# Half tiles of V loaded through GpSimd's DMA queue instead of SyncE's

## What was changed

The loads of `half_values` move from SyncE's program to GpSimd's. A unit's half tiles come in three parts (the four sink partitions; two parts of the other 64 partitions) instead of five, and count on a semaphore of their own, on which the product with V waits in addition. The first two units' half tiles are issued by GpSimd after it has made the bands and the identity; those of each later unit follow the widening copy and the weight work of every sixth step. SyncE keeps `raw` and `values`.

```diff
-    RAW_LANDED, V_LANDED = 16 * len(RAW_PARTS), 16 * 7
+    RAW_LANDED, V_LANDED = 16 * len(RAW_PARTS), 16 * 2
...
+        halves_loaded = [sem(f"halves_loaded{b}") for b in range(2)]
...
                 for lo in range(0, NB, NB // 2):
                     part = slice(lo, lo + NB // 2)
                     sp.dma_start(values[n % 2][:, part, :], blocks[:, part, :]).then_inc(v_loaded[n % 2], 16)
-                sp.dma_start(half_values[n % 2][HALF:TAIL, :, :], halves[HALF:TAIL, :, :]).then_inc(v_loaded[n % 2], 16)
-                for lo in range(0, 2 * NB, NB // 2):
-                    part = slice(lo, lo + NB // 2)
-                    sp.dma_start(half_values[n % 2][0:HALF, part, :], halves[0:HALF, part, :]).then_inc(v_loaded[n % 2], 16)
...
+            def load_halves(n):
+                if n > 1:
+                    pool.wait_ge(out_ready, NB // 2 * (n - 1))
+                b, pair = unit(n)
+                halves = v_halves[b, pair, :, :].rearrange("p (n d) -> p n d", n=2 * NB)
+                pool.dma_start(half_values[n % 2][HALF:TAIL, :, :], halves[HALF:TAIL, :, :]).then_inc(halves_loaded[n % 2], 16)
+                for lo in (0, NB):
+                    part = slice(lo, lo + NB)
+                    pool.dma_start(half_values[n % 2][0:HALF, part, :], halves[0:HALF, part, :]).then_inc(halves_loaded[n % 2], 16)
+
+            def loads_and_weights(it, s):
+                first_weights(it, s)
+                n, rest = divmod(it * BODY + s + 1, NB)
+                if rest == 0 and 2 <= n < UNITS:
+                    load_halves(n)
...
-            unrolled([once_a_group(D_LAG, widen)], first_weights)
+            for n in range(2):
+                load_halves(n)
+            unrolled([once_a_group(D_LAG, widen)], loads_and_weights)
...
                 if i == 0:
                     pe.wait_ge(v_loaded[b], V_LANDED * (it + k // BODY) + V_LANDED)
+                    pe.wait_ge(halves_loaded[b], 48 * (it + k // BODY) + 48)
```

More of the change, by code:

```diff
@@ L417, in load_values @@
                 blocks = v[b, pair, :, :].rearrange("p (n d) -> p n d", n=NB)
-                halves = v_halves[b, pair, :, :].rearrange("p (n d) -> p n d", n=2 * NB)
                 for lo in range(0, NB, NB // 2):
```

## The program it belongs to

```python
def _attn_ref(q, k, v, n_sink, window):
    scores = scale * np.matmul(q, k.transpose(0, 1, 3, 2))
    is_sink = pos[None, :] < int(n_sink)                  # n_sink = 4
    rel = pos[:, None] - pos[None, :]
    in_window = (rel >= 0) & (rel < int(window))          # window = 128
    scores = np.where(is_sink | in_window, scores, -1000000000.0)
    a = np.exp(scores - np.max(scores, axis=-1, keepdims=True))
    a = a / (np.sum(a, axis=-1, keepdims=True) + 1e-09)
    return np.matmul(a, v)
...
x = attn_out.transpose(0, 2, 1, 3).reshape(B * S, H * D)
h = x @ w_in;  x = (h * np.clip(h + 3.0, 0.0, 6.0) / 6.0) @ w_out
h = x @ w_in2; x = (h / (1.0 + np.exp(-1.702 * h))) @ w_out2
```

## Where the time went without the edit

| | before |
|---|---|
| time, median of 3 runs | 595.75 us (594.83 to 596.88) |
| time of the profiled execution | 596.08 us |
| its span in the profile | 594.2 us |
| TensorE (PE) busy | 586.7 us, 99% of the span |
| VectorE (DVE) busy | 406.3 us, 68% |
| ScalarE (ACT) busy | 271.0 us, 46% |
| GpSimd (POOL) busy | 163.4 us, 28% |
| DMA issues of `half_values` from SyncE | 40 (32 of 96 KB, 8 of the sink rows) |
| DMA traffic | 121.47 MB, 204 GB/s on average |

### Its profile

The page is one execution under the profiler, slowest core; times in us unless marked ns, Lnnn a source line. Parts: engine busy times, 40 slices in busy tenths (PEclk is TensorE's granted clock), DMA queues, the critical chain, the costliest instruction groups (busy, mean ns, idle before and its releaser), DMA issues.

```text
span 594.2 us, 12672 instructions
## 1 busy us (share of the span) xinstructions
PE 586.7 (99%) x4825; PEld 528.2 (89%) x4825; DVE 406.3 (68%) x816; ACT 271.0 (46%) x599; POOL 163.4 (28%) x167
## 2 busy tenths in 40 slices
PE   9999999999999999999999999999999999999997
PEld 7888889989899898998989899898998989899896
DVE  7799977689985556764565986899655566645543
ACT  6789865646552323433134664465322134322322
POOL 1235335789600000000003788892000000000000
PEclk9999999999999999999999999999999999999999
DMA  8777672767964635445351587688548354465601
GB/s 230 224 196 207 183 299 80 306 235 272 407 243 138 230 128 192 180 146 225 124 216 66 197 297 285 215 323 316 191 140 302 126 211 162 157 214 194 233 15 71
DMA packets 23116, 121.47 MB, mean 204 GB/s; under 512 B 2816, under 2 KB 11264, under 8 KB 16928
## 3 DMA queue, kind: packets, MB, share of 16 engines
q1 hardware_dynamic: 22640, 120.52, 57.1%
q10 hardware_dynamic: 432, 0.39, 0.2%
HBM read 88.39 MB, written 32.51 MB: 203 GB/s over the span
## 4 chain that ended last, share of the span: by engine, by line
PE 88%; DVE 4%; issue 2%; ACT 2%; SPq 1%; POOL 1%; DMA 1%; DVEq 0%; ACTq 0%; POOLq 0%
PE psum L1042 12%; PE psum L1044 12%; PE psum L1043 12%; PE psum L1083 7%; PE psum L1082 7%; PE psum L1084 7%; PE psum L1077 6%; PE psum L1078 6%; PE psum L1079 6%; PE psum L963 2%; PE psum L1005 2%; PE psum L980 1%; PE psum L981 1%; DVE gated L903 1%; PE psum L990 1%
## 5 line engine op out<-in xcount | busy, mean ns | idle before, releaser
L1042 PE MATMUL psum<-x_split,up_split 128*128 128x256 f32 x672 | 190.6, 284 | 0.4 <-POOL up_split L540 0.4
L1044 PE MATMUL psum<-x_split,up_split 128*128 128x256 f32 x672 | 190.1, 283 | 0.0
L1043 PE MATMUL psum<-x_split,up_split 128*128 128x256 f32 x672 | 190.1, 283 | 0.0
L1042 PEld LDWEIGHTS psum<-x_split,up_split 128*128 128x128 f32 x672 | 128.8, 192 | 3.7 <-POOL up_split L540 1.7
L1043 PEld LDWEIGHTS psum<-x_split,up_split 128*128 128x128 f32 x672 | 128.8, 192 | 1.6
L1044 PEld LDWEIGHTS psum<-x_split,up_split 128*128 128x128 f32 x672 | 128.8, 192 | 0.0
L540 POOL TENSOR_TENSOR up_split<-up_raw,up_split 128x512 fp32r<-128x512 f32 (+1 forms) x32 | 38.2, 1211 | 185.5 <-ACT up_split L624 185.5
L885 DVE TENSOR_TENSOR hidden<-psum,hidden 128x512 f32<-128x512 f32 x48 | 32.9, 686 | 77.7 <-PE psum L1044 77.7
L683 ACT ACTIVATE gated<-hidden,one_half 128x512 f32<-128x512 f32 x48 | 32.4, 717 | 99.2 <-DVE hidden L896 99.2
L1077 PE MATMUL psum<-gated_split,down_split 128*128 128x512 f32 x192 | 75.0, 391 | 0.0
L1078 PE MATMUL psum<-gated_split,down_split 128*128 128x512 f32 x192 | 75.0, 391 | 0.0
(11 more groups left out here) (89 smaller groups left out, 1005.4 us busy)
## 6 DMA issues: line engine op xcount, KB each, us to landing
up_split<-kept_up SPq DMA_DIRECT2D x32, 1792.0 KB, 7.4
kept_up<-up_split SPq DMA_DIRECT2D x16, 1792.0 KB, 8.6
up_raw<-w SPq DMA_DIRECT2D x16, 512.0 KB, 4.6
down_raw<-w SPq DMA_DIRECT2D x16, 512.0 KB, 9.3
raw<-qk SPq DMA_DIRECT2D x28, 195.5 KB, 3.4
values<-v_keys SPq DMA_DIRECT2D x16, 192.0 KB
half_values<-v_halves SPq DMA_DIRECT2D x32, 96.0 KB
out<-y_stage SPq DMA_DIRECT2D x12, 256.0 KB, 8.6
```

The lines of the kernel that those rows point to most:

```text
L1042: pe.matmul(product_at(q), w_high, x_high, start=d == 0, stop=False)
L1043: pe.matmul(product_at(q), w_high, x_low, start=False, stop=False)
L1044: last = pe.matmul(product_at(q), w_low, x_high, start=False, stop=d == 1)
```

## On the chip

Run time went up by 0.87%.

| | before | after |
|---|---|---|
| time, median of 18 runs each | 596.27 us | 601.5 us |
| lowest and highest | 594.41, 599.46 us | 598.05, 607.84 us |
| ratio, 95% interval | | 1.0087 (1.0066 to 1.0108): slower |
| profiled execution: time, span | 596.08, 594.2 us | 598.35, 596.4 us |
| TensorE busy | 586.7 us | 586.4 us |

The kernel became slower by 0.87%, some 5 us, with the same work on TensorE. Executions of the changed kernel differ by up to 10 us among themselves. The profiled one is among the fastest, so its trace shows less than half of the loss. The ratios, here and in the experiments, leave out executions over 1.5% above the fastest of their kernel (here the one of 607.84 us); the medians are of all.

What follows compares the result with a forecast made beforehand. The prediction took TensorE to bound the attention stage, almost never idle. It summed 595.75 us - 0.9 us (wait gone) + 1.3 us (late copy) to about 596.1 us, and predicted 596.0 us, range 594.0 to 601.0 us.

Steps and rivals of the forecast that it cites:

- three DMA issues a unit on GpSimd: All that the change adds: issues in front of the next widening copy, which TensorE needs for its transposes; 1 us each.
- The gain of 0.9 us: Attention stage: SyncE, free of five issues a unit, loads queries and keys earlier; TensorE's one wait vanishes, 0.9 us, 0.15%.
- The price of an issue on GpSimd: No row prices a DMA issue from GpSimd; estimated at 1 us, above SyncE's 0.60 us.
- a dearer issue: At 1.5 us an issue, the start overruns by 2 us, six units by about 1 us each; about 603 us.
- The loss of 1.3 us by a late widening copy: Copy at 54.85 us delayed about 2.1 us by three issues; TensorE's transposes leave 0.8 us of room; loss about 1.3 us.

## Looking back

### Why the prediction was wrong

The prediction was 596.0 us, within noise of no change; measured were 601.5 us, slower by 0.87%. The step that failed is the list of costs: the prediction had "three DMA issues a unit on GpSimd" as all that the change adds. It asked when queries and keys are issued, but not when the half tiles (V in blocks of 64 keys, loaded for each of eight units, a unit being a batch and a pair of heads) are themselves issued and land once they have left SyncE's queue. With the half tiles put back on SyncE, in the same three parts, the kernel took 597.75 us.

- **The gain of 0.9 us.** The forecast was that TensorE's one wait for queries and keys (0.87 us at 42 us) would vanish because SyncE issues that load sooner. It vanished, but a wait of 0.89 us for the same kind of load came up at 13 us. There the load was issued sooner than before and landed later, its last part 8.75 us after its issue. Why is open: with the half tiles of the second unit issued later the wait was gone, but with those of the first two units back on SyncE's queue it stood in three of four profiled executions (1.10 to 1.72 us).
- **The price of an issue on GpSimd.** It was put at 1 us; it takes 0.53 to 0.57 us (the first of all 0.67 us), close to the 0.60 us that most of these loads took on SyncE. The way named as the strongest to the slower side, a dearer issue, did not happen.
- **The loss of 1.3 us by a late widening copy.** The copy came right behind the issues with no idle time left, but TensorE did not idle before the transpose that needs it. In the profiled execution after the change none of TensorE's waits is put down to GpSimd's copies.

What cost the time is the move of the half tiles to GpSimd. With the same three parts and the same extra semaphore, but all half tiles on SyncE, the kernel took 597.75 us (ratio 1.0022, 1.0004 to 1.0040); on GpSimd's queue it took 601.5 us (1.0087, 1.0066 to 1.0108). So the move makes about three quarters of the loss, and the smaller number of issues with the extra semaphore the rest. In the traces the half tiles are late for two reasons. They are issued later: from the third unit on, 3.3 to 5.9 us later than before, while TensorE needed them 2.0 to 2.9 us later. And they take longer to land: on average 6.4 us after a unit's last issue, against 4.5 us with the same parts on SyncE. For the last unit TensorE was ready at 82.15 us, and the last issue, at 75.42 us, took 6.9 us to land. By estimate neither alone would have made TensorE wait: on SyncE the load landed after 3.6 us, and was issued 4.0 us earlier against TensorE's need.

No run separates these two, nor either of them from SyncE's reaching its next loads sooner. That the loads land later because two queues share the DMA engines is a reading. The Trainium skill, "DMA: Bandwidth & Descriptors", section "Queues, rings and completion order", says that each DMA engine takes turns between the queues that have work for it, packet by packet; the trace fits that, with packets of both queues in the same 0.2 us, but does not show the turns. It is not that SyncE's queue alone delivers in order: with the first two units' half tiles on it, a part of queries and keys issued at 6.29 us took 7.7 us to land, and a part of V issued after it, at 6.76 us, took 4.9 us.

The time is lost on TensorE in three ways. The first is waiting for loads. In the profiled execution it waited for half tiles at 11 and 82 us (0.37 and 0.34 us) and for queries and keys at 13 us (0.89 us). The half tiles are the clearest mark of the move: in all six profiled kernels whose last five units load through GpSimd, TensorE waited for them between 45 and 90 us, for 0.34 to 4.69 us in total. (One of these waits, of 1.49 us, the profile puts down to VectorE, but the half tiles landed 0.1 us before it ended.) In the four in which SyncE loads those units, the half tiles were there over 2 us ahead.

The second way is stops where the program has no wait: at 17, 28 and 41 us (0.76, 0.61 and 0.94 us), 2.4 to 2.7 us after a packet of the instruction queue starts. They are not bound to the second queue: one of 0.40 us stood at 21.6 us before the change, and one of 2.13 us at 17 us with all half tiles on SyncE. Waits and stops together are 3.9 us, against 1.3 us before the change.

The third way is the clock. Where only the last six units loaded through GpSimd, the profiled execution stopped for 2.44 us and then ran at a granted clock of 0.50 (1.2 GHz) from about 31 to 38 us, by estimate some 3.5 us more. After the change the mean clock was below 0.999 in 14 of 18 executions (median 602.8 us) and full in four (median 599.1 us); before it was below in 5 of 57. So, by estimate, about 3 us of the 5 are waits and stops at full clock, and the rest comes with the lower clock.

Theories that fell: that the first two units make the loss (back on SyncE alone, 602.25 us; they alone on GpSimd, 598.69 us); that the third unit's load makes it (it alone on GpSimd, 597.29 us; all from the fourth on, 600.07 us). That SyncE's running ahead makes it was not settled: paced by small loads, which add traffic of their own, the kernel took 604.35 us. The loss rises with the number of units on GpSimd's queue, from a ratio of 1.0031 with one over 1.0055 with five to 1.0087 with all eight. How it splits between late half tiles and late instructions in a typical execution is open: each kernel was profiled once, and the intervals of neighbouring numbers of units overlap. That the stops without a wait are late instructions was argued: from the packets, from their standing at only five places of the program in ten traces, and from one stop that went away when 512 KB of loads were moved out of its time. What makes the packets late was not shown by itself.

### What to carry to other kernels

A load moved to another engine's queue does not only take its issue along: it is issued when that engine's program comes to it (here up to 5.9 us later), and it can take longer to land (here 6.4 us on average instead of 4.5). Ask of every load when it has to land and what will be in flight with it, not only when it can be issued. Where TensorE is always busy, a short stop can cost more than its length, because the clock can fall afterwards, so look at the clock of many executions and not only at one profile. And do not explain a single stop by a change before you know how much it differs between executions: one wait here was absent in one execution and 1.72 us in another of the same program up to that point.

### What the runs showed of the hardware

TensorE can stop where neither the program nor a semaphore tells it to: in ten traces only at five places, 116 to 121 matmuls apart, and the stop ends 2.2 to 3.0 us after a packet of the instruction queue starts (16 KB, by 0.39 MB in 24 packets). Before the change one of these packets came 2.4 us ahead of its place, with nothing to spare. The Trainium skill, "Runtime: NRT & Kernel Launch", section "Instruction fetch mechanics", says that an engine fetches its instructions in blocks through a DMA queue and that crossing a block is "mostly hidden"; here, with the share of the DMA engines at 0.99, a stop at such a place lasted 2.44 us.

A stop of 1.31 us at 17 us left the clock at 1.00 in one execution, while after one of 2.13 us it was at 0.50 from 18 to 20 us in another. The length alone does not decide: in one and the same execution a wait of 1.64 us at 14 us was followed by 0.50 until 18 us, and a stop of 1.76 us at 42 us by 1.00.
